# The causal mask moves from TensorE to VectorE, and the Q and weight splits from VectorE to GpSimd

### What is the reference?

```python
def _attn_ref(q, k, v, s):
    B, H, S, D = q.shape                     # 4, 8, 576, 64
    scores = 1.0 / np.sqrt(D) * np.matmul(q, k.transpose(0, 1, 3, 2))
    causal = np.triu(np.ones((S, S), dtype=bool), k=1)
    cum = np.cumsum(np.maximum(s, 0.0), axis=-1)
    bias = -(cum[:, :, :, None] - cum[:, :, None, :])
    scores = np.where(causal, -1000000000.0, scores + np.minimum(bias, 0.0))
    scores = scores - np.max(scores, axis=-1, keepdims=True)
    attn = np.exp(scores)
    attn = attn / (np.sum(attn, axis=-1, keepdims=True) + 1e-09)
    return np.matmul(attn, v)

def reference(...):
    x = attention output as (2304, 512)
    x = rms_norm(x) * g;  x = (silu(x @ w_gate) * (x @ w_val)) @ w_out    # d_ff 1536
    h = x @ w_in;         return (h - tanh(h)) @ w_out2                   # d_ff 2048
```

### Which lines change?

The bf16 mask matmuls go; VectorE reads a float32 mask from SBUF and adds it in the instruction that scales the scores and takes the minimum. The scores of 576 keys are cut into 288 and 288 in two PSUM banks, where they were 512 and 64. The decay rows land in KD straight from DRAM, where GpSimd copied them; the upper half of QO is copied from QA by a DMA within SBUF, where GpSimd computed it. GpSimd does the subtraction for Q's low part and both operations of the weight split, which VectorE did. Q and K come doubled from the host side and land with one DMA each, where two DMAs read the same rows. The small constant is added to the exponentials' sum by a reduction over two columns. The first pair is prepared as before, with its order changed.

```diff
@@ -278,14 +252,17 @@
             def load_qk(b, p, j):
 
                 for raw, src in ((Kraw, kT), (Qraw, qT)):
-                    for half in range(2):
-                        sp.dma_start(raw[half * D:(half + 1) * D, j],
-                                     src[bass.ds(b * PAIRS + p, 1)].rearrange("a p h s -> (a p) h s")
-                                     ).then_inc(qk_in[j], 16)
+                    sp.dma_start(raw[:, j], src[bass.ds(b * PAIRS + p, 1)].rearrange("a p h s -> (a p) h s")
+                                 ).then_inc(qk_in[j], 16)
 
             def load_decay(b, p):
                 rows = cum_dram[bass.ds(b * H + 2 * p, 2)]
-                sp.dma_start(Draw[D:D + 2], rows.rearrange("h c s -> c h s")).then_inc(decay_in, 16)
+                sp.dma_start(KD[D:D + 2, p % 2].bitcast(F32), rows.rearrange("h c s -> c h s")
+                             ).then_inc(decay_in[p % 2], 16)
+
+            def load_qo(b, p):
+                sp.dma_start(QO[0:D, p % 2].bitcast(F32), QA[0:D, p % 2].bitcast(F32)
+                             ).then_inc(qo_in[p % 2], 16)
 
             def load_v(b, p, j):
                 vb = v[bass.ds(b, 1), :, 2 * D * p:2 * D * (p + 1)]
...
@@ -301,37 +278,43 @@
                              ).then_inc(w_in[p % 2], 16)
 
             load_qk(0, 0, 0)
-            sp.wait_ge(cum_step, 5)
             for row, part in enumerate((cum_hi, cum_lo)):
+                sp.wait_ge(cum_step, 4 + row)
                 for hh in range(2):
-                    sp.dma_start(Draw[D + row:D + row + 1, hh], part[hh:hh + 1].bitcast(F32)
-                                 ).then_inc(decay_in, 16)
+                    sp.dma_start(KD[D + row:D + row + 1, 0, hh].bitcast(F32), part[hh:hh + 1].bitcast(F32)
+                                 ).then_inc(decay_in[0], 16)
+            load_qk(0, 1, 1)
             sp.dma_start(cum_dram[:, 0], cum_hi.bitcast(F32)).then_inc(cum_out, 16)
             sp.dma_start(cum_dram[:, 1], cum_lo.bitcast(F32)).then_inc(cum_out, 16)
-            load_qk(0, 1, 1)
-            sp.wait_ge(cum_out, 32)
             load_v(0, 0, 0)
             for p in range(2):
                 load_weights(0, p)
             sp.dma_start(gcol[:], g_col).then_inc(gcol_in, 16)
-            sp.wait_ge(decay_set, 1)
-            load_decay(0, 1)
+            sp.wait_ge(cum_out, 32)
 
             def load_ahead(b, p, last=False):
 
-                ahead = not last or p + 2 < PAIRS
-                at = (b + (p + 2) // PAIRS, (p + 2) % PAIRS)
-                if ahead:
-                    sp.wait_ge(q_lo, 2 * (b * PAIRS + p + 1))
-                    load_qk(*at, p % 2)
-                    sp.wait_ge(decay_set, b * PAIRS + p + 2)
+                at, after = (b + (p + 1) // PAIRS, (p + 1) % PAIRS), (b + (p + 2) // PAIRS, (p + 2) % PAIRS)
+                if not last or p + 1 < PAIRS:
+                    wait(sp, scores_done, 2 * (b * STEPS + QB * p))
                     load_decay(*at)
+                    sp.wait_ge(q_hi, 2 * (b * PAIRS + p + 2))
+                    load_qo(*at)
+                if not last or p + 2 < PAIRS:
+                    if isinstance(b, int) and b * PAIRS + p == 0:
+                        sp.wait_ge(qo_first, 2)
+                        sp.wait_ge(klo_first, 2)
+                        sp.wait_ge(qlo_first, 2)
+                    else:
+                        sp.wait_ge(k_lo, 2 * (b * PAIRS + p))
+                        sp.wait_ge(q_lo, 2 * (b * PAIRS + p))
+                    load_qk(*after, p % 2)
                 if not last or p + 1 < PAIRS:
                     wait(sp, pv_done, b * STEPS + QB * p)
-                    load_v(b + (p + 1) // PAIRS, (p + 1) % PAIRS, (p + 1) % 2)
-                if ahead:
+                    load_v(*at, at[1] % 2)
+                if not last or p + 2 < PAIRS:
                     sp.wait_ge(w_lo, b * PAIRS + p + 1)
-                    load_weights(*at)
+                    load_weights(*after)
 
             for p in range(PAIRS):
                 load_ahead(0, p)
...
@@ -366,52 +349,58 @@
         @block.gpsimd
         def _(pool):
             pool.memset(ident[:], 0.0).then_inc(const_step, 1)
-            pool.memset(maskb[:], 0.0).then_inc(const_step, 1)
+            pool.memset(mask[:], 0.0).then_inc(const_step, 1)
             pool.wait_ge(const_step, 2)
             pool.affine_select(out=ident[:], in_=ident[:], compare_op=ALU.not_equal, fill=1.0, base=0,
-                               pattern=[[-1, P]], channel_multiplier=1).then_inc(const_step, 1)
-
-            pool.affine_select(out=maskb[:], in_=maskb[:], compare_op=ALU.is_ge, fill=MASKED / SCALE, base=0,
                                pattern=[[-1, P]], channel_multiplier=1).then_inc(consts, 1)
-            pool.wait_ge(const_step, 3)
-            pool.tensor_copy(identb[:], ident[:]).then_inc(consts, 1)
-
-            def prepare(b, p, hh):
-
-                j = p % 2
-                if hh == 0:
-                    pool.wait_ge(qk_in[j], 4 * 16 * (2 * b + p // 2 + 1))
-
-                    wait(pool, scores_done, 2 * (b * STEPS + QB * (p - 1)))
-                    pool.wait_ge(decay_set, b * PAIRS + p)
-                    pool.nop(nofuse=True)
-                pool.tensor_scalar(KA[:, j, hh], Kraw[:, j, hh], 1.0, 1.0, ALU.mult, ALU.mult
-                                   ).then_inc(k_hi, 1)
-                pool.tensor_scalar(QO[0:D, j, hh], Qraw[0:D, j, hh], 1.0, 1.0, ALU.mult, ALU.mult)
-                pool.wait_ge(k_hi, 2 * (b * PAIRS + p) + hh + 1)
+
+            pool.affine_select(out=mask[:, S - P:], in_=mask[:, S - P:], compare_op=ALU.is_ge, fill=MASKED / SCALE,
+                               base=0, pattern=[[-1, P]], channel_multiplier=1).then_inc(consts, 1)
+
+            def prepare(b, p):
+
+                j, k = p % 2, b * PAIRS + p
+                pool.wait_ge(qk_in[j], 2 * 16 * (2 * b + p // 2 + 1))
+
+                wait(pool, scores_done, 2 * (b * STEPS + QB * (p - 1)))
                 pool.nop(nofuse=True)
-                pool.tensor_tensor(KD[0:D, j, hh], Kraw[0:D, j, hh], KA[0:D, j, hh].bitcast(F32), ALU.subtract)
-                pool.tensor_scalar(QA[:, j, hh], Qraw[:, j, hh], 1.0, 1.0, ALU.mult, ALU.mult
-                                   ).then_inc(q_hi, 1)
-
-            def prepare_decay(b, p):
-
-                pool.wait_ge(decay_in, 16 * (b * PAIRS + p + 4))
-                pool.wait_ge(q_hi, 2 * (b * PAIRS + p) + 2)
+                for hh in range(2):
+                    pool.tensor_scalar(QA[:, j, hh], Qraw[:, j, hh], 1.0, 1.0, ALU.mult, ALU.mult
+                                       ).then_inc(q_hi, 1)
+                for hh in range(2):
+                    pool.tensor_scalar(KA[:, j, hh], Kraw[:, j, hh], 1.0, 1.0, ALU.mult, ALU.mult
+                                       ).then_inc(k_hi, 1)
+                pool.wait_ge(qo_in[j], 16 * (2 * b + p // 2 + j))
+                pool.wait_ge(k_hi, 2 * k)
+                pool.wait_ge(q_hi, 2 * k + 2)
                 pool.nop(nofuse=True)
-                pool.tensor_scalar(KD[D:D + 2, p % 2], Draw[D:D + 2], 1.0, 1.0, ALU.mult, ALU.mult
-                                   ).then_inc(decay_set, 1)
+                for hh in range(2):
+                    pool.tensor_tensor(KD[0:D, j, hh], Kraw[0:D, j, hh], KA[0:D, j, hh].bitcast(F32), ALU.subtract
+                                       ).then_inc(k_lo, 1)
+                    q = QA[D:2 * D, j, hh]
+                    pool.tensor_tensor(q, Qraw[D:2 * D, j, hh], q.bitcast(F32), ALU.subtract).then_inc(q_lo, 1)
+
+            def weights(b, p):
+
+                dst = [WA[:, bass.ds(2 * b + p // 2, 1), i, p % 2 * DM:(p % 2 + 1) * DM] for i in range(2)]
+                raw = WRAW[:, p % 2:p % 2 + 1]
+                pool.wait_ge(w_in[p % 2], 16 * (2 * b + p // 2 + 1))
+                pairs = min(b * PAIRS + p + 1, B * PAIRS - 1) if isinstance(b, int) else b * PAIRS + p + 1
+                pool.wait_ge(k_lo, 2 * pairs)
+                pool.wait_ge(q_lo, 2 * pairs)
+                pool.nop(nofuse=True)
+                pool.tensor_copy(dst[0], raw).then_inc(w_hi, 1)
+                pool.wait_ge(w_hi, b * PAIRS + p + 1)
+                pool.nop(nofuse=True)
+                pool.tensor_tensor(dst[1], raw, dst[0].bitcast(F32), ALU.subtract).then_inc(w_lo, 1)
 
             def batch(b, last=False):
                 for p in range(PAIRS):
                     if not (last and p == PAIRS - 1):
-                        at = (b + (p + 1) // PAIRS, (p + 1) % PAIRS)
-                        for hh in range(2):
-                            prepare(*at, hh)
-                        prepare_decay(*at)
-
-
-            pool.wait_ge(qk_in[0], 4 * 16)
+                        prepare(b + (p + 1) // PAIRS, (p + 1) % PAIRS)
+                    weights(b, p)
+
+            pool.wait_ge(qk_in[0], 2 * 16)
             for hh in range(2):
```

(120 more changed lines are left out.)

### Where does the old version spend its time?

How to read it: one execution, slowest core, us unless ns; L and a number is a source line. 1 busy time by engine, 2 the same in 40 slices (tenths; PEclk the granted TensorE clock), 3 DMA queues, 4 the chain that set the end, 5 groups by cost and what they waited for, 6 DMA issues and landing times.

```text
span 1144.2 us, 19844 instructions
## 1 busy us (share of the span) xinstructions
PE 1103.7 (96%) x7028; PEld 1010.1 (88%) x7028; DVE 508.3 (44%) x1276; ACT 424.8 (37%) x1031; POOL 133.0 (12%) x162
## 2 busy tenths in 40 slices
PE   4999989989999999999999999999999999999998
PEld 3777767767999999999999999999999999999997
DVE  7789878986443132232232233442323232232322
ACT  3566656665343122222231233442323232232322
POOL 4554445443000000000000000000000000000000
PEclk9999989999999999999999999999999999999999
DMA  6444334411320000000000012220000000000000
GB/s 163 122 124 123 104 84 122 123 33 33 89 65 1 1 1 0 0 0 0 0 1 0 0 55 84 74 84 1 28 1 27 0 27 0 0 27 0 27 0 27
DMA packets 47765, 47.26 MB, mean 41 GB/s; under 512 B 3262, under 2 KB 39102, under 8 KB 47706
## 3 DMA queue, kind: packets, MB, share of 16 engines
q1 hardware_dynamic: 47706, 46.52, 14.9%
HBM read 41.63 MB, written 4.87 MB: 41 GB/s over the span
## 4 chain that ended last, share of the span: by engine, by line
PE 91%; DVE 4%; issue 2%; DMA 1%; SPq 1%; ACT 0%; DVEq 0%; ACTq 0%
PE HP L979 15%; PE HP L977 15%; PE HP L978 15%; PE YP L978 10%; PE YP L977 10%; PE YP L979 10%; PE TP L915 5%; PE OP L931 4%; PE SC L898 3%; PE OP L943 2%; PE SC L899 2%; DVE RE L686 1%; PE SC L903 1%; DVE PR L680 1%; DVE PT L698 1%
## 5 line engine op out<-in xcount | busy, mean ns | idle before, releaser
L977 PE MATMUL HP<-XS,WA 128*128 128x384 f32 x576 | 194.6, 338 | 0.3 <-ACT AC L531 0.3
L979 PE MATMUL HP<-XS,WA 128*128 128x384 f32 x576 | 193.0, 335 | 0.0
L978 PE MATMUL HP<-XS,WA 128*128 128x384 f32 x576 | 192.7, 335 | 0.0
L785 DVE TENSOR_TENSOR AC<-AC,HP 128x384 f32<-128x384 f32 (+2 forms) x78 | 40.3, 523 | 294.4 <-PE HP L979 294.4
L836 DVE TENSOR_TENSOR AC<-HP,AC 128x384 f32<-128x384 f32 (+1 forms) x108 | 54.3, 512 | 215.7 <-ACT AC L593 215.7
L593 ACT ACTIVATE AC<-HP 128x384 f32<-128x384 f32 x96 | 47.2, 492 | 215.2 <-PE HP L979 214.7
L977 PEld LDWEIGHTS HP<-XS,WA 128*128 128x128 f32 x576 | 108.2, 188 | 3.0 <-issue 0.5
L978 PEld LDWEIGHTS HP<-XS,WA 128*128 128x128 f32 x576 | 108.1, 188 | 2.4
L451 ACT ACTIVATE PR<-PR,NM 64x64 f32<-64x64 f32 (+4 forms) x160 | 89.5, 560 | 52.9 <-DVE PR L680 51.1
L979 PEld LDWEIGHTS HP<-XS,WA 128*128 128x128 f32 x576 | 108.1, 188 | 0.0
L915 PE MATMUL TP<-ident,PR 128*128 128x128 f32 (+1 forms) x480 | 88.1, 289 | 16.5 <-DVE PT L698 9.6
(11 more groups left out here) (114 smaller groups left out, 2118.7 us busy)
## 6 DMA issues: line engine op xcount, KB each, us to landing
X<-in_w SPq DMA_DIRECT2D x52, 256.0 KB, 3.2
Kraw<-in_kT SPq DMA_DIRECT2D x32, 288.0 KB, 4.4
Qraw<-in_qT SPq DMA_DIRECT2D x32, 288.0 KB, 5.6
out_rows<-OS SPq DMA_DIRECT2D x18, 256.0 KB, 2.2
Vt<-in_v SPq DMA_DIRECT2D x16, 256.0 KB, 3.0
WRAW<-in_w SPq DMA_DIRECT2D x16, 256.0 KB, 3.1
Vt<-in_v SPq DMA_DIRECT2D x16, 32.0 KB, 1.9
Draw<-cum_scratch SPq DMA_DIRECT2D x15, 9.0 KB
```

What stands on the lines that cost most here:

```text
L785: dve.tensor_tensor(AC[:, m % 2, cols], AC[:, m % 2, cols], HP[:, 1, cols], ALU.mult).then_inc(prod_done if part is None else prod_part, 1)
L977: pe.matmul(dst, w(0), x(0), start=start, stop=False)
L978: pe.matmul(dst, w(0), x(1), start=False, stop=False)
L979: return pe.matmul(dst, w(1), x(0), start=False, stop=stop)
```

### How fast was the old version?

| | before |
|---|---|
| time, median of 3 runs | 1143.03 us (1142.82 to 1145.59) |
| span of the profiled execution | 1144.2 us |
| PE busy in the span | 1103.7 us (96%) |
| DVE (VectorE) busy in the span | 508.3 us (44%) |
| POOL (GpSimd) busy in the span | 133.0 us (12%) |
| 180 to 220 us: PE / DVE / ACT / POOL busy, of 40 us | 37.05 / 36.43 / 25.38 / 19.24 us |
| 220 to 260 us: PE / DVE / ACT / POOL busy, of 40 us | 36.07 / 35.70 / 27.21 / 19.59 us |
| granted TensorE clock, share of full, 180 to 260 us | 1.00 |
| share of time the DMA engines are busy, 180 to 220 us | 0.40, at 100 GB/s |

### What was expected?

Attention was taken as bound by TensorE, stalling at pair boundaries where VectorE is late. Savings of 1.0, 0.1 and 1.0 us a pair, times about 15, gave 31 us, less 1: 1113 us, 8 in 10 between 1100 and 1127.

### Did it help?

New time over old: 0.9686, so faster.

The kernel after takes 1107.61 us (median of 4 runs, 1106.80 to 1111.58), the kernel before, beside it, 1144.31 us. The ratio is 0.9686, with a 95% interval of 0.9667 to 0.9706: 36.7 us or 3.1% less. The forecast was 1113 us, between 1100 and 1127.

The account below looks back on a forecast made before the run.

Parts of the forecast that it names:

- late arrivals of GpSimd: In attention, GpSimd was expected to arrive late now and then; 1 us was taken off the 31 us saved.
- TensorE's stream is shorter by the mask: In attention, removing 12 mask matmuls a pair from TensorE was taken to save 1.0 us a pair.
- The balanced cut: In attention, cutting 576 keys into 288 and 288 was to save perhaps 0.1 us a pair more.
- VectorE is no longer late: At pair boundaries, VectorE falls some 4 us a pair; TensorE's idle time, about 1.1 us a pair, should mostly go.
- GpSimd's new load: In attention, GpSimd works about 10.3 us a pair plus waiting for QO; its cycle of about 13.4 us just meets TensorE's need.
- The way to a slower kernel that was named: QO's transfer queues behind weight and QK loads over 7 us; GpSimd's cycle 16.3 us, time near 1155 us; chance of slower 0.04.

### Why was the prediction right?

The time is 36.7 us shorter, and 30 us was forecast: 2.1 us for each of about 15 pairs, less one for late arrivals of GpSimd. The main cause is that attention's unit of work, a pair of heads, went from 15.57 to 13.18 us in the steady stretches, and that this unit stayed bound by TensorE. It has two parts that need each other.

**TensorE's stream is shorter by the mask.** Forecast was 1.0 us a pair from twelve short bf16 matmuls, read from how little each adds in the chain (0.13 us at most) and not from its listed 234 ns. With ten of them put back the pair grew by 0.97 us. (The 0.13 us was read where the granted clock was 0.50, from 148 to 152 us; at a clock of 1.00 the same chain shows 0.07 us, and 0.14 us at the block of 64 rows.) The listed 234 ns would have given 2.3 us for ten. The balanced cut, forecast at 0.1 us, measured 0.25 us: with 512 and 64 keys put back the pair is 13.43 us.

**VectorE is no longer late.** Forecast was 1.0 us a pair; what the mask and the cut leave is 2.39 - 0.97 - 0.25 = 1.17 us. That remainder is a difference and was not measured by itself; the small add changed alone took 1.12 us off the pair of the kernel before, which is nearly all of it. Two things made VectorE late. One was an addition to two numbers a partition that took up to 1231 ns while GpSimd was at work; done as a reduction it never takes more than 158 ns, and this edit alone took the kernel before from 1145.6 to 1130.1 us. In the trace of before, every such addition over 300 ns overlaps an instruction of GpSimd. A page of the Trainium skill bears on it: "SBUF — State Buffer", section "Who interferes with whom", says that `tensor_scalar` can enter a mode in which it needs the port pair shared with GpSimd, and that `tensor_reduce` cannot on this chip. The trace agrees: 155 to 1231 ns against 143 to 158. The other was load: with Q's low part and the weight split given back to VectorE the kernel took 1121.5 us, 13.9 more, in part because the copy of the weights took 1.22 us on average there instead of 0.60.

**The parts need each other.** The prediction added them up, which gave nearly the right sum for the whole, but would be wrong for a part. Mask and cut alone took 5.3 us off the kernel before, and TensorE then waited 27 us before its transposes instead of 14.5. The mask put back into the finished kernel cost 8.3 us. The small add changed alone was worth 15.5 us on the kernel before, and 8.6 us on the finished one.

**GpSimd's new load.** Forecast was a cycle of 13.4 us, just at TensorE's need. Measured is 13.44 us on average, with a wait of 2.6 us for QO's transfer in it. The transfer took 3.3 us, not the 4.4 taken from a neighbouring row. TensorE's steady pair is 13.18 us, so the cycle sits at the limit, even slightly above it, and was harmless because the start and the turn of the loop give GpSimd time: with KD's subtractions moved ahead of that wait GpSimd waits 2.3 us a pair for TensorE, and the pair stayed at 13.18 us. The way to a slower kernel that was named, a transfer behind others for over 7 us, did not come.

**The sum came out near in part by luck.** In the two profiled executions the feed-forward layers start 34.1 us sooner. The first scores start at 11.36 us instead of 13.36, 2.0 us that no term of the forecast had; which part of the change gives them was not tested. The first two pairs take 30.25 us instead of 34.33. Ten steady pairs give 23.4 us together, nine of them 2.3 to 2.4 us each where 2.1 was forecast. The pair at the turn of the loop takes 16.30 us instead of 20.55. The last three pairs, to the first matmul of the feed-forward layers, take 49.20 us instead of 49.64: of the 7.2 us due there, 0.4 came. Terms that were too small and a loss that was left out offset one another.

**The clock takes part of it.** The loss at the end lies where the granted clock of the kernel after is 0.50 for some 10 us from near 210 us, 5.1 us of shortfall, behind TensorE's waits while ScalarE loads the square root's table. At the start TensorE waits 4.3 us for GpSimd's split of the second pair, and the granted clock is 0.50 for 7 us behind that. That is hardly a net loss against the kernel before, whose matmuls are slow until about 36 us (about 19 us in the kernel after) although the clock's row reads 1.00 there: its first two pairs take 3.2 us more than two steady ones, and 3.9 us more in the kernel after. So the shortfalls read from the rows, 10.2 us after and 3.4 us before, do not measure what the change gave back. What they do show is beside the kernel with the mask back on TensorE: ten mask matmuls of 0.97 us a pair, 15.5 us over sixteen pairs, cost 8.3 us there, because the row of that kernel's profile shows no lower clock from 20 us to the end of attention and its mask costs nothing in the first pair, where it fills the wait. Moving KD's subtractions ahead of the wait for QO's transfer let the second head of the second pair start at 24.64 us instead of 26.91, kept the clock up behind it, and took 1103.3 us. Filling the wait near 205 us as well kept the clock at 1.00 there, where it was 0.79 and 0.78, and gave 1100.7 us, though that last step is within the intervals.

What stays open: how much of the 36.7 us the clock takes in a typical run. It varies from run to run (over the span 0.990 to 0.996 in the four runs of the kernel after, and the slowest, 1111.58 us, is the one at 0.990; that one was profiled). How long the slow start lasts is known only for the profiled executions. Useless matmuls put in TensorE's way at the second pair did not settle it: in their profile TensorE came there 2.4 us later and had no wait to fill. Nor was it tested alone what the single loads of Q and K and the decay rows' direct landing are worth.

### What carries over to other kernels?

Price an instruction in a full stream by what it adds between its neighbours' starts, not by its listed duration: here 0.1 us against 0.234. When one engine sets the time and another is nearly as full, shortening the first buys little until the second has room; take work off both in one change, or test them together. Look for tiny instructions with long times beside a busy GpSimd, and after any gain look at where the faster engine now falls idle, since here an idle TensorE paid twice, once in waiting and once in clock.

### What did the runs show of the hardware that was not expected?

- The same addition on two elements a partition has a median of 244 ns and a maximum of 1231 ns in the kernel before, with GpSimd at work about half of the time, and a median of 365 ns and a maximum of 1385 ns where GpSimd works three quarters of it. The profile books the waiting as busy time. All 39 that last over 300 ns in the kernel before overlap an instruction of GpSimd, and none of the 33 that overlap none lasts over 170 ns.
- VectorE's scale, add of a second operand from SBUF and minimum over the row take 756 ns for 576 elements, and without the operand 753 ns.
- At the start of the program matmuls run slowly although the granted clock reads 1.00: the matmul of the low parts over 448 keys lasts 0.57 us at 16 us and 0.37 us at 172 us in the kernel after. The slow stretch ends near 19 us there and near 36 us in the kernel before, where TensorE works with more pauses from 20 to 28 us. "TensorE: Matmul & The Clock Gate" of the Trainium skill, section "What's actually happening", says that the default state is the throttled one and that activity releases it. The trace agrees in the durations, and the clock row does not show it.
- A copy of 288 KB within SBUF on the hardware queue lands in 3.3 us, and GpSimd makes the same values in 1.3 us.
